# Unread products in the drain, tile 7's logits a place earlier, and waits of TensorE split or moved

## What was changed

1. The two halves of scores number 1 go to banks 4 and 5 and no longer wait for the copy of scores number 0.
2. VectorE's three steps that rename the experts, and the one that marks the picked experts of tile 3, leave the threshold loop and come after its last mask.
3. In the drain TensorE makes unread products of 128x512 (`fill`): 4, 4, 4 and 7 in steps 72 to 75, then 13 ahead of the first slot's transposes and 4 behind them. Tile 7's logits come ahead of the transposes of row 70 instead of behind them.
4. In each slot the second half of the hidden rows is transposed behind two of the eight down parts, not ahead of all.
5. Layer 2's very first down part waits for its hidden rows part by part.

```diff
+        def score_bank(p):
+            return MB if p == 1 else SB
...
-                if g is GB and part == 1:
-                    yield from turn_experts(step)
-                names = turned_less if g is GB else ecol_less
-                nc.vector.tensor_tensor(g.onehot[:, a:b, :], over_e(g.lidx[:, a:b], n), over_t(names[:, :], n), ALU.is_equal).then_inc(g.hot_made, 1)
-                yield
+                if g is GA:
+                    nc.vector.tensor_tensor(g.onehot[:, a:b, :], over_e(g.lidx[:, a:b], n), over_t(ecol_less[:, :], n), ALU.is_equal).then_inc(g.hot_made, 1)
+                    yield
...
+            def name_picked(n):
+                nc.vector.tensor_tensor(GB.onehot[:, 0:n, :], over_e(GB.lidx[:, 0:n], n), over_t(turned_less[:, :], n), ALU.is_equal).then_inc(GB.hot_made, 1)
...
             clock.now = 1000
             for _ in work_beside:
                 pass
+            turn_experts()
             for run in divide(T - 1, slice(0, H - 2), (T - 1) * 2, x_most):
                 run()
             for _ in pick(GB, 1, GB.tiles - 1, 2):
                 pass
+            name_picked(GB.tiles - 1)
...
-                if p >= 1:
+                if p >= 2:
                     pe.wait_ge(sc_copied, p)
...
-                        last = nc.tensor.matmul(bank[:, SB + i, 0:HS], query[pp, c, :], key[pp, c, cols], start=(j == 0), stop=(j == len(pairs) - 1))
+                        last = nc.tensor.matmul(bank[:, score_bank(p) + i, 0:HS], query[pp, c, :], key[pp, c, cols], start=(j == 0), stop=(j == len(pairs) - 1))
...
+            def fill(bk, n):
+
+                if bk == MB + 2:
+                    pe.wait_ge(a_ys, SPREAD - 1)
+                pe.wait_ge(w1_high, DC)
+                for i in range(n):
+                    nc.tensor.matmul(bank[:, bk, :], w1h[:, i % DC, 0:P], w1h[:, i % DC, 0:512], start=True, stop=True)
...
                 turn_slot(s + 1)
-                turn_hidden(1)
...
                 for f in range(FC):
+                    if f == 2:
+                        turn_hidden(1)
...
                     att_times_v(p - AV_LAG)
+                if logits_at(p) == T - 2:
+                    x_logits(T - 2)
+                if HEADS <= p < AV_END - 1:
+                    fill(MB + 2, 4 if p < HEADS + 3 else 7)
                 if 0 <= p - TR_LAG < HEADS and p != AV_END - 1:
                     transpose_att(p - TR_LAG)
-                if logits_at(p) is not None:
+                if logits_at(p) is not None and logits_at(p) != T - 2:
                     x_logits(logits_at(p))
...
+            fill(MB, 13)
             turn_slot(0)
+            fill(MB, 4)
             for s in range(GB.tiles):
                 slot(s)
...
             def down_part(e, t):
                 b, o = t // TB, t % TB * P
-                if t % TB == 0:
+                if t % TB == 0 and not (is_first(e) and t == 0):
                     pe.wait_ge(h_split, e * (NBLK * FC) + (b * FC + FC) + BASE)
...
                 for f in range(FC):
+                    if is_first(e) and t == 0:
+                        pe.wait_ge(h_split, f + 1 + BASE)
```

More of the change, by code:

```diff
@@ L791, in copy_scores @@
                     act.wait_ge(att_made, g + 1 - RING + 1)
-                nc.scalar.activation(sc[:, g % RING:g % RING + 2, cols], bank[:, SB:SB + 2, 0:HS],
+                nc.scalar.activation(sc[:, g % RING:g % RING + 2, cols], bank[:, score_bank(p):score_bank(p) + 2, 0:HS],
                                      ACT.Copy, scale=float(D) ** -0.5).then_inc(sc_copied, 1)
@@ L1178, in pick, with see_first @@
                 step(nc.vector.tensor_reduce(out=g.lidx[:, a:b], in_=g.lg_a2[:, a:b, :], axis=AX.X, op=ALU.min))
-                if g is GB and part == 1:
-                    yield from turn_experts(step)
-                names = turned_less if g is GB else ecol_less
-                nc.vector.tensor_tensor(g.onehot[:, a:b, :], over_e(g.lidx[:, a:b], n), over_t(names[:, :], n), ALU.is_equal).then_inc(g.hot_made, 1)
-                yield
-            def turn_experts(step):
+                if g is GA:
+                    nc.vector.tensor_tensor(g.onehot[:, a:b, :], over_e(g.lidx[:, a:b], n), over_t(ecol_less[:, :], n), ALU.is_equal).then_inc(g.hot_made, 1)
+                    yield
+            def see_first():
                 nc.vector.tensor_copy(first_less[:, :], GB.lidx[:, 0:1]).then_inc(first_seen, 1)
@@ L1192, in turn_experts @@
                 nc.vector.tensor_scalar(first_i[:, :], first_less[:, :], float(E), None, ALU.add).then_inc(first_made, 1)
+                yield
+            def turn_experts():
+                step = step_of(GB)
                 step(nc.vector.tensor_scalar(turned_less[:, :], ecol[:, :], first_less[:, :], None, ALU.add))
@@ L1208, in pick_last @@
                 dve.wait_ge(g.rank_made, 1)
-                dve.wait_ge(g.hot_made, 3)
+                dve.wait_ge(g.hot_made, 2)
                 go(g, nc.vector.tensor_copy(g.onehot[:, t, :], hot_last[:, :]))
@@ L1348, in beside @@
                 yield from pick(GB, 0, 1, 1)
+                yield from see_first()
             work_beside = beside()
@@ L1608, in ranks @@
                 n, rows = g.tiles, bank[:, g.rank_bank, :]
-                pe.wait_ge(g.hot_made, 1 if g is GA else 2)
+                pe.wait_ge(g.hot_made, 1)
                 hot = g.onehot[:, :, :].rearrange("p t e -> p (t e)")
@@ L1617, in last_ranks @@
                 n, rows = GB.tiles, bank[:, GB.rank_bank, :]
-                pe.wait_ge(GB.hot_made, 3)
+                pe.wait_ge(GB.hot_made, 2)
                 nc.tensor.matmul(rows[:, (n - 1) * E:n * E], before[:, :], hot_last[:, :], start=False, stop=False)
```

## What the kernel has to compute

```python
# attention over B=2, H=8, S=576, D=64, keeping the scores that reach the 32nd largest of each row
scores = scale * np.matmul(q, k.transpose(0, 1, 3, 2))
kth = np.partition(scores, -top_k, axis=-1)[..., -top_k:-top_k + 1]
scores = np.where(scores >= kth, scores, -1000000000.0)
attn = softmax(scores); x = attn @ v              # x: 1152 tokens x 512
# layer 1: each token goes to one of E=8 experts
logits = x @ w_gate + modality_bias[modality_id]; e_idx = np.argmax(logits, axis=1)
h = np.maximum(x[mask] @ w1[e], 0.0)              # 512 -> 1024
out[mask] = gate_w[mask, None] * (h @ w2[e])      # 1024 -> 512
# layer 2: all tokens through all 4 experts, weighted by p
h = np.maximum(x @ w1[e], 0.0)
out += p[:, e:e + 1] * (h @ w2[e])
```

## Where the time went without the edit

| what | value |
|---|---|
| median of 3 runs | 914.25 us (913.47 to 915.35) |
| the profiled execution's own time, and its span | 913.67 us, 911.9 us |
| TensorE busy | 862.8 us, 95% of the span |
| VectorE, ScalarE, GpSimd busy | 550.0, 341.7, 296.4 us |
| TensorE's mean granted clock in the span | 0.953 |
| chain that ended last, by engine | TensorE 70%, VectorE 21%, GpSimd 3% |
| TensorE from 0 to 380 us, waiting at the scores (L1551) for ScalarE's copy of scores (L792) | 2.1 us in 4 waits, longest 0.7 us |
| second half of group A's last down (L1658), from 403.05 us, at clock 1.00 | 3.68 us |
| VectorE's last threshold ends, its two masks (L1365) end | 380.28, 381.13 and 382.16 us |
| VectorE idle before L1131 at 390.23 us, for the copy of the product with V | 4.49 us |

### One profiled run, no edit

One profiled execution on the slowest core, in us unless ns is written; L12 is line 12 of the kernel. 1 busy time (PEld: TensorE's weight loads), 2 busy tenths in 40 slices (PEclk: granted clock), 3 DMA queues, 4 the chain that ended last, 5 costly groups with the idle time before them and its releaser, 6 DMA issues.

```text
span 911.9 us, 13566 instructions
## 1 busy us (share of the span) xinstructions
PE 862.8 (95%) x4885; PEld 725.5 (80%) x4885; DVE 550.0 (60%) x1087; ACT 341.7 (37%) x726; POOL 296.4 (33%) x243
## 2 busy tenths in 40 slices
PE   6799999968999899888999999999999999999998
PEld 5688888855666666757878989889898999899886
DVE  6999999999999999833482633323141422332121
ACT  5455555545665566412572512212030311222010
POOL 7886676648686679302110300000000000000000
PEclk8599999988999999768999999999999999999999
DMA  9320000050463554027283510202002200000001
GB/s 204 99 93 25 12 13 13 13 197 24 137 211 116 197 177 147 13 85 270 75 321 130 202 66 1 92 1 93 1 1 93 92 0 0 0 0 0 35 20 49
DMA packets 49394, 75.60 MB, mean 83 GB/s; under 512 B 24624, under 2 KB 24624, under 8 KB 49328
## 3 DMA queue, kind: packets, MB, share of 16 engines
q1 hardware_dynamic: 43088, 60.62, 19.7%
q0 software_dynamic: 4160, 13.63, 4.8%
q10 hardware_dynamic: 2080, 0.52, 0.3%
HBM read 63.49 MB, written 11.27 MB: 82 GB/s over the span
## 4 chain that ended last, share of the span: by engine, by line
PE 70%; DVE 21%; POOL 3%; issue 2%; ACT 2%; DMA 1%; SPq 0%; DVEq 0%; ACTq 0%; POOLq 0%
PE bank L1502 17%; PE bank L1504 17%; PE bank L1503 17%; DVE work L1113 10%; DVE top L1118 7%; PE bank L1673 6%; PE bank L1563 5%; DVE top L1104 3%; PE bank L1551 2%; PE bank L1497 2%; PE bank L1533 2%; POOL v_one L628 1%; ACT w2h L896 1%; DMA b_xs_raw<-x_dram,b_tok_i 1%; PE bank L1658 1%
## 5 line engine op out<-in xcount | busy, mean ns | idle before, releaser
L1118 DVE MAX8 top<-work 128x8 f32<-128x576 f32 x216 | 152.4, 743 | 0.0
L667 POOL TENSOR_SCALAR att<-sc,top 128x576 f32<-128x576 f32 x70 | 120.8, 1726 | 83.8 <-DVE top L1118 83.6
L1502 PE MATMUL bank<-xT,w1h 128*128 128x384 f32 x384 | 128.7, 335 | 0.2 <-issue 0.2
L1439 DVE SCALAR_TENSOR_TENSOR hT<-bank,hT 128x384 fp32r<-128x384 f32 x96 | 52.8, 557 | 126.1 <-ACT hT L1016 125.6
L1504 PE MATMUL bank<-xT,w1h 128*128 128x384 f32 x384 | 128.4, 334 | 0.0
L1503 PE MATMUL bank<-xT,w1l 128*128 128x384 f32 x384 | 128.3, 334 | 0.0
L1016 ACT ACTIVATE hT<-bank 128x384 fp32r<-128x384 f32 x96 | 46.9, 492 | 194.1 <-PE bank L1504 194.1
L1502 PE MATMUL bank<-w2h,hT 128*128 128x512 f32 x288 | 112.2, 390 | 1.2 <-issue 1.2
L1504 PE MATMUL bank<-w2l,hT 128*128 128x512 f32 x288 | 112.2, 390 | 0.0
L1503 PE MATMUL bank<-w2h,hT 128*128 128x512 f32 x288 | 112.2, 389 | 0.0
L1113 DVE MATCH_REPLACE8 work<-top,work 128x576 f32<-128x576 f32 x144 | 106.4, 744 | 0.0
(11 more groups left out here) (272 smaller groups left out, 1434.1 us busy)
## 6 DMA issues: line engine op xcount, KB each, us to landing
w_raw<-in_moe_w_dram SPq DMA_DIRECT2D x92, 512.0 KB, 6.2
q_raw<-in_q_dram SPq DMA_DIRECT2D x18, 128.0 KB, 3.0
v_one<-in_v_dram POOLq DMA_DIRECT2D x18, 128.0 KB, 5.1
out_dram<-x_tok SPq DMA_DIRECT2D x9, 256.0 KB, 2.0
y_dram<-zero POOLq DMA_DIRECT2D x2, 1024.0 KB, 7.2
w_early<-in_moe_w_dram SPq DMA_DIRECT2D x4, 512.0 KB, 7.9
y_dram<-b_ys POOLq DMA_DIRECT2D x7, 256.0 KB, 4.1
k_raw<-in_k_dram SPq DMA_DIRECT2D x6, 256.0 KB, 4.8
```

The costliest lines, as they stand in the source:

```text
L667: nc.gpsimd.tensor_scalar(att[:, g % ATR, :], sc[:, g % RING, :], top8[:, g % RING, 3, 7:8], None, ALU.is_ge).then_inc(keep_made, 1)
L1118: nxt = nc.vector.max(out=top8[:, g % RING, i + 1, :], in_=work[:, j, :])
L1439: nc.vector.scalar_tensor_tensor(out=hTl(b)[:, f, :], in0=bank[:, HB + f % 4, 0:BW], scalar=0.0, in1=f32(hTh(b)[:, f, :]), op0=ALU.max, op ...
L1502: nc.tensor.matmul(dst, high_lhs, high_rhs, start=start, stop=False)
```

## A guess before measuring

TensorE was taken to set the end where the change acts, often at half clock. Savings summing to 13.9 us, less 1.9 us for a possible clock drop, gave 902.2 us, between 898.0 and 907.0.

## On the chip

The kernel now needs 0.5% less time.

The changed kernel took 909.91 us (median of 5 runs, 908.04 to 910.72) against 914.25 us (913.15 to 915.35) before; the ratio is 0.995, with a 95% interval of 0.9938 to 0.9963. That is 4.3 us less, about a third of the 12 us forecast. The profiled execution is one of those five, the one of 909.91 us, with a span of 908.2 us.

A forecast was written before the change was run, and what follows sets the result against it.

The forecast's parts named there:

- The drain at full clock: From 381.3 to 396.5 us: nearly free unread products keep the clock at 1.00, saving about 6.5 of 15.2 us.
- Group A's down at full clock: Group A's first half of down takes about 3.7 us instead of 6.12; the table becomes later, saving 1.3 us.
- a second fall of the clock: Sparse products from 381 to 390 us may drop the clock once, putting group A's down at half clock; 1.9 us deducted.
- Slot 0: Slot 0, at 0.50 until 418.3 us before: thirteen products at 0.23 instead of 0.43 us give 2.6 us.
- Waits for hidden rows: TensorE's waits for hidden rows: about 1 us of 2.7 us goes, as six products remain to hide later transposes' copies.
- VectorE's steps out of the loop: Threshold loop: four VectorE steps leave it, saving 0.7 us.
- Scores into banks of their own: First scores: their copy is no longer waited for, saving 0.6 us.
- layer 2's first down: Layer 2's first down: its wait is saved, 1.2 us.
- The way to a slower kernel: Clock falls anyway; 36 unread products take 0.43 us each, some 4 us ahead of needed work: 918 us; slower: 0.03.

## Review

### Why the prediction was wrong

The forecast was 902.2 us with a lower and upper bound of 898 and 907 us; 909.91 us was measured. Its direction was right, and its sum was nearly three times too large. The main cause of the measured outcome is that four small VectorE steps left the threshold loop: that part alone, put into the kernel before, brought 2.6 of the 4.3 us (912.14 us, ratio 0.997, interval 0.9959 to 0.9981). What else was won, in the drain, in slot 0 and at layer 2's start, was in good part taken back by the later transposes of the hidden rows: with those alone put back the changed kernel took 907.46 us, ratio 0.9918 instead of 0.995. Two steps of the forecast failed, the drain (6.5 us less forecast, 2 us measured) and the waits for hidden rows (1 us less forecast, 4 us more measured).

**The drain at full clock, 6.5 us: the first step that failed.** It assumed that unread products stand where TensorE waits, and so cost nothing, and that the clock then stays up. Neither was so. The products of steps 72 to 74 lie between the products with V and the next transposes, and the next step's products wait for those transposes and ScalarE's copy of them. Without any unread products in the drain the last three steps, from one start of products with V to the next, took 9.75 us together (365.53 to 375.28 us), with them 11.61 us (366.07 to 377.68 us), so TensorE came later to the seven of step 75. These ran at half clock for 3.21 us, and row 70's transposes began 3.4 us after their mask was ready. Behind them the clock was 1.00 until 390 us, and it had fallen again by 392 us.

From the mask to group A's down the changed kernel took 13.42 us against 15.38 before. Without the 19 products it took 14.38 us, so 1 us of the 2 is theirs; the other may be the logits' earlier place, which was not tried alone. Even the 2 us is the better case. In the three traces with the slots' transposes put back, wholly or in part, the same drain code took 15.2 to 15.3 us, 0.1 to 0.2 us less than before. TensorE reached the drain later there (its first unread products began at 368.2 to 368.4 us instead of 367.11), and its clock had been at 0.50 for a while near 340 us (0.83 between 335 and 345 us, against 1.00 in the changed kernel's trace). That the one made the other is not shown. With the last seven left out a trace that was otherwise like these took 16.09 us, with the clock at 0.50: the seven cost 3.1 us in the queue and gave back 0.8 us more than that.

**Group A's down at full clock, 1.3 us: 0.3 us.** The forecast took 1.9 us off for a second fall of the clock. That fall came, in the ranks: from 388 to 390 us the clock was 1.00 and TensorE was busy for 1.44 of the 2 us, from 390 to 392 us it was 0.52. The first half of the down, up to the token sums, took 5.2 us (392.67 to 397.88) instead of 5.5 (396.51 to 402.06), and VectorE's table was ready ahead of its end again.

**Slot 0, 2.6 us: right in size.** From its first product to its first transposes it took 4.20 us (409.12 to 413.32) instead of 6.86. The thirteen products ahead of it have a price, though: TensorE was on them until the transposes of the gathered rows began, and the time from the gather's issue to these grew from 6.4 to 7.0 us. With the transposes of the hidden rows put back, leaving out the 17 products as well made this part of the profiled execution 2.0 us longer; the medians of the two kernels didn't differ (907.18 and 907.46 us), so the worth in the mean is open.

**Waits for hidden rows, 1 us saved: 4 us lost, the second step that failed, and the larger miss.** The waits were read from TensorE's side, where 0.25 us per slot stood to be removed ahead of the second half's transposes. The other side was left out: ScalarE makes the copy of the second half and then splits the next expert's weights, 8 pieces of about 1 us, before it can pass the next slot's hidden rows on. In the slots with a new expert ScalarE sets the pace, and in one of them the later transposes put its copy 1.94 us later and the splitting behind it 1.49 us later. From slot 0's first transposes to layer 2's first product the changed kernel took 92.66 us, before it 88.58, and with the transposes put back 88.65. With the late place kept in the two slots that have no weights to split behind or ahead of them, the kernel took 907.33 us, and those slots were 0.10 and 0.16 us shorter than with the early place: the move is good there and bad elsewhere.

**VectorE's steps out of the loop, 0.7 us: 2.5 us.** The mechanism was right, the size taken from what such steps usually cost. In the loop they stood 2.51 us (298.69 to 301.20 us), because two of them, each on 128x8 numbers, took 1.26 and 0.68 us. Behind the last mask the same steps took 0.22, 0.17, 0.17 and 0.20 us, while VectorE had nothing else to do. The changed kernel's loop was 3.05 us shorter, and the 0.55 us beyond the 2.5 come from a step of group A that the change doesn't touch: on 128x3 numbers, it took 0.14 us in this trace and 0.70 us in that of before. In four other traces with the change another step of group A was the longer one, and the loop was 1.9 to 2.0 us shorter.

**Scores into banks of their own, 0.6 us, and layer 2's first down, 1.2 us: as forecast.** From the first scores to the first threshold search 2.21 us passed instead of 2.87 (2.00 to 2.63 in the other five traces with the banks changed). The change's stretch in layer 2 was 1.48 us shorter, and TensorE no longer waits ahead of its first down part (1.22 us before). In the profiled execution the first scores themselves began 1.83 us later than in that of before; in four of the six other traces they began at 11.5 us, as before, so that is not the change's.

**The way to a slower kernel** was that the clock falls in spite of the products. It fell for a part of the drain only, and the gain elsewhere was larger than what that cost.

### What to carry to other kernels

Work that is put in to hold the clock is free only if nothing behind it in the same queue, at any step, waits longer for it; in a pipeline of step lengths that hang on another engine's copy it lengthens each step. Before a hand-over is moved later to hide a wait on one engine, look at what the other engine does right behind it: here a wait of 0.25 us was removed and 7.8 us of splitting was started 1.49 us later. Before two traces are compared for what an edit did in one stage, see that the engine arrives there at the same time in both: against the changed kernel's trace the seven products would have seemed to be worth 2.7 us, against a trace that was the same up to them it was 0.8 us. Small steps on an engine that sets the pace are to be priced by their rows in that place, not by their size.

### What the runs showed of the hardware that was not expected

A VectorE step on 128x8 numbers took 1.26 us, from 299.30 to 300.56 us, where the same step took 0.17 us with GpSimd at rest. GpSimd's own product of two inputs ran from 299.12 to 300.54 us, so the two ended within 0.02 us of each other. The Trainium skill, in "SBUF — State Buffer", section "SBUF: two separate sides", says that VectorE, in an instruction with two SBUF inputs, and a GpSimd instruction that reads SBUF take a shared pair of ports as an exclusive lock, and that the later one is blocked for the other's whole instruction. By that rule this trace agrees, with the ends at 300.54 and 300.56 us.

No run took GpSimd's instruction away, but one step of group A, the same code in all traces, makes the comparison. In the trace with the second half's transposes put back:

```profile
173.69 1.42 POOL L673 TENSOR_TENSOR att<-att,ex 128x576 f32<-128x576 f32 x1
173.85 1.29 DVE L1176 TENSOR_TENSOR a_lg_a<-logits,a_lmax 128x24 f32<-128x24 f32 x1
```

and in the changed kernel's:

```profile
174.85 0.18 DVE L1176 TENSOR_TENSOR a_lg_a<-logits,a_lmax 128x24 f32<-128x24 f32 x1
175.11 1.41 POOL L673 TENSOR_TENSOR att<-att,ex 128x576 f32<-128x576 f32 x1
```

In the four traces in which the step began behind GpSimd's product it took 1.10 to 1.38 us and ended 0.03 to 0.05 us after it; in the four in which it began 0.10 to 0.26 us ahead of the product it took 0.18 us. So the length follows the meeting with GpSimd. Steps with one input were held too: one on 128x8 numbers took 1.50 us in the changed kernel, to 362.39 us, beside a GpSimd product that ended at 362.36 us, and 0.15 to 0.39 us in its other places. The 0.68 us of the step behind the 1.26 us ended with none of GpSimd's instructions: it began 0.08 us into the next one and ended 0.76 us into it. Why is open.

The idle time of TensorE between group A's down and the unread products, for which the profile names no cause, was 1.46 to 1.52 us in the changed kernel and in the three other traces that have those products and either all 19 products of the drain or none, but 6.18 us in the trace without the seven. That kernel's ten runs were spread over 8.2 us, those of the changed kernel over 2.7. What made the difference was not tried.

The granted clock differs between executions of the same code: between 335 and 345 us, where the changed kernel and its variants run the same code, it was 0.83 in four traces and 1.00 in two, and without unread products near slot 0 the means of four runs went from 0.962 to 0.970. Gains of this kind are read better as lengths between like events than as totals.
